# Two 64-row matmuls side by side in place of two full ones, in a convolution followed by two feed-forward layers

## The chip, the cores and the metric

The kernel runs on one core of a Trainium2 chip. The metric is the device time of one execution in microseconds, median over several runs.

## The reference

```python
# x: (2, 4096, 192); weight: (8 heads, 7 taps); per head 24 channels
w = softmax(weight, axis=-1)
x = causal_convolution(x, w)              # 7 taps, one filter per head
h = x @ moe_w_in                          # 192 -> 2048
g = where(h >= 1, h, where(h <= -1, 0, (h + 1) ** 2 / 4))
x = g @ moe_w_out                         # 2048 -> 192
h = x @ moe2_w_in
g = h / (1 + exp(-1.702 * h))
out = g @ moe2_w_out                      # 8192 tokens x 192, float32
```

## The kernel before

All data are float32 in effect: each operand of a product is split into a rounded part (hi) and what is left (lo), both in a type that TensorE multiplies in one pass, and a product is the sum of hi·hi, hi·lo and lo·hi.

The 8192 tokens are 16 tiles of 512. Tokens lie on the free axis, so a tile is 512 columns. The hidden layer of 2048 is cut into 16 blocks of 128 (`F_TILES`); one block of one tile is a step, numbered `n = tile * 16 + s`, 256 steps for each of the two layers. The model width of 192 is 128 channels ("main") and 64 ("rest", `DR = 64`). A moving operand is therefore three tensors, `hi` and `lo` (128 channels each) and `rest`, which holds the 64 last channels twice: their rounded part in one half of the partitions and their remainder in the other. The weights `rest_hi` and `rest_lo` hold the rounded part and the remainder of the last 64 weight rows, each in both halves. In x's `rest` the rounded part is in the upper partitions (64 to 127) and so it is in y's, where y is the output of the first layer and the input of the second.

The function `five` sums up one block of the hidden layer in one PSUM bank with five matmuls of 128 rows and 512 columns: three for the main channels, one with `rest_hi` and one with `rest_lo`. `up1` does it for a step of the first layer in bank `h[0]`, `up2` for a step of the second layer in bank `h[1]`. `down1` multiplies the activated block of the first layer by `w_out` (five matmuls of 512 columns into two banks), `down2` that of the second layer (four pairs of 384 and 192 columns into four banks).

Each engine runs a program written out by hand, slot by slot; a slot is one step of the first layer and, 24 steps later (`BEHIND = F_TILES + 8`), that of the second layer. In slot n TensorE issues `up1(n)`, `up2(n - 24)`, `down1(n - 1)` and `down2(n - 25)`. The first 24 slots have no second layer ("solo", with four banks in turn), the last 24 no first layer. The order on each engine is the order of the code, and engines wait for each other by semaphores.

For a step of the first layer VectorE clips (`clipped`, line 835), ScalarE squares (line 664), VectorE takes the maximum with the bank (`gated1`, line 844, which counts `gate1_ready` up), ScalarE rounds it (line 670) and VectorE forms the remainder (`residue1`, line 850). For a step of the second layer ScalarE applies the activation twice, rounded (line 677) and in full (line 680, `gate2_ready`), and VectorE forms the remainder (`residue2`, line 856). `up1` waits for `gate1_ready` and `up2` for `gate2_ready`, because each layer has a single bank in most slots. GpSimd computes the convolution of a tile ahead (lines 410 and 417); ScalarE and VectorE bring it into the transposed form.

At the start of a tile `take_y` on ScalarE and VectorE turns the two output banks of the first layer into y's `hi`, `lo` and `rest`, in three parts.

Of the kernel before, what the change touches and what calls it, by code (L numbers as in the profile page):

```python
# [4 lines left out]
FP32 = mybir.dt.float32  # L5
FP32R = mybir.dt.float32r
ALU = mybir.AluOpType
ACT = mybir.ActivationFunctionType
# [11 lines left out]
def conv_mlp_mlp(nc, x, conv_w, w_in1, w_out1, w_in2, w_out2, out):  # L20
    P = 128
# [10 lines left out]
    F_TILES = FF // P  # L32
    DM = P
    DR = D - DM
# [7 lines left out]
    BEHIND = F_TILES + 8  # L42
    SOLO_LAG = 2
    SOLO_BANKS = 4
    AHEAD_FROM = F_TILES + SOLO_LAG
# [6 lines left out]
    ALONE2 = ALL_STEPS - BEHIND  # L52
# [8 lines left out]
    with ExitStack() as ctx:  # L61
# [6 lines left out]
        in_hi = [sb(f"in_hi{m}", [P, FF], FP32R) for m in (1, 2)]  # L68
        in_lo = [sb(f"in_lo{m}", [P, FF], FP32R) for m in (1, 2)]
        rest_hi = [sb(f"rest_hi{m}", [P, FF], FP32R) for m in (1, 2)]  # L70
        rest_lo = [sb(f"rest_lo{m}", [P, FF], FP32R) for m in (1, 2)]
# [17 lines left out]
        x_set = [[sb(f"x_{k}_{side}", [P, TT], FP32R) for k in ("hi", "lo", "rest")] for side in "ab"]  # L89
        y_set = [[sb(f"y_{k}_{side}", [P, TT], FP32R) for k in ("hi", "lo", "rest")] for side in "ab"]  # L90
        y_part = sb("y_part", [P, TT])
# [23 lines left out]
        wp_ready = sem("wp_ready")  # L115
# [11 lines left out]
        x_from_dve = sem("x_from_dve")  # L127
        h1_ready = sem("h1_ready")
        clip_ready = sem("clip_ready")
        square_ready = sem("square_ready")  # L130
        gate1_ready = sem("gate1_ready")
        g1_hi_ready = sem("g1_hi_ready")
        g1_lo_ready = sem("g1_lo_ready")
        down1_done = sem("down1_done")
        h2_ready = sem("h2_ready")
# [5 lines left out]
        y_from_act = sem("y_from_act")  # L141
# [44 lines left out]
        def bank1(step):  # L186
            return solo_banks[step.n % SOLO_BANKS] if alone1(step) else h[0]
# [5 lines left out]
        def bank2(step):  # L193
            if isinstance(step.n, int) and step.n >= ALONE2:
                return h[step.n % 2]
            return h[1]
# [100 lines left out]
        def chunk_of(m, kind, c):  # L297
            return m * N_CHUNKS + CHUNKS.index((kind, c))
# [199 lines left out]
        def _(pe):  # L498
            def five(dst, m, s, moving):
# [5 lines left out]
                nc.tensor.matmul(dst, rest_hi[m][:, cols], rest[:, :], start=False, stop=False)  # L505
                return nc.tensor.matmul(dst, rest_lo[m][:, cols], rest[:, :], start=False, stop=True)  # L506

            def first_up():

                dst = bank1(Step(0, 0, 0, F_TILES))[:, :]  # L510
                hi, lo, rest = x_set[0]
                cols = slice(0, P)
                pe.wait_ge(w_hi_ready, 1)
                pe.wait_ge(x_from_act, 1)
                nc.tensor.matmul(dst, in_hi[0][:, cols], hi[:, :], start=True, stop=False)
                pe.wait_ge(w_ready, 1)
                nc.tensor.matmul(dst, in_lo[0][:, cols], hi[:, :], start=False, stop=False)
                pe.wait_ge(x_from_dve, 1)
                nc.tensor.matmul(dst, in_hi[0][:, cols], lo[:, :], start=False, stop=False)
                pe.wait_ge(w_ready, 2)  # L520
                pe.wait_ge(x_from_dve, 2)
                nc.tensor.matmul(dst, rest_hi[0][:, cols], rest[:, :], start=False, stop=False)
                nc.tensor.matmul(dst, rest_lo[0][:, cols], rest[:, :], start=False, stop=True).then_inc(h1_ready, 1)

            def up1(step):
                if isinstance(step.n, int) and step.n == 0:
                    first_up()
                    return
                if isinstance(step.n, int) and step.tile == 0:
                    if step.s == F_TILES // 4:  # L530
                        pe.wait_ge(w_ready, 4)
                    if step.s == F_TILES // 2:
                        pe.wait_ge(wp_ready, chunk_of(0, "rest", 1) + 1 - DVE_CHUNKS)
                if step.s == 0:
                    pe.wait_ge(x_from_dve, (step.tile + 1) * 2)
                if isinstance(step.n, int) and step.n <= BEHIND:

                    if step.n >= SOLO_BANKS:
                        pe.wait_ge(g1_lo_ready, step.n - SOLO_BANKS + 1)
                else:  # L540
                    pe.wait_ge(gate1_ready, step.n)
                five(bank1(step)[:, :], 0, step.s, x_set[step.side]).then_inc(h1_ready, 1)

            def up2(step):
                if isinstance(step.n, int) and step.tile == 0 and step.s in (0, F_TILES // 2):
                    pe.wait_ge(wp_ready, chunk_of(1, "rest", 0 if step.s == 0 else 1) + 1 - DVE_CHUNKS)
                if step.s == 0:
                    pe.wait_ge(y_from_dve, (step.tile + 1) * 3)
                if isinstance(step.n, int) and step.n == 0:
                    pe.wait_ge(g1_lo_ready, BEHIND - SOLO_BANKS + 2)  # L550
                elif isinstance(step.n, int) and step.n == ALONE2:
                    pe.wait_ge(gate1_ready, ALL_STEPS)
                elif isinstance(step.n, int) and step.n > ALONE2:
                    pe.wait_ge(gate2_ready, step.n - 1)
                else:
                    pe.wait_ge(gate2_ready, step.n)
                five(bank2(step)[:, :], 1, step.s, y_set[step.side]).then_inc(h2_ready, 1)

            def down1(step):
# [54 lines left out]
            def slot(tile, side, s):  # L614
                one = back(tile, side, s, 0)
                two = back(tile, side, s, BEHIND)
                solo = is_solo(tile, s)

                ahead = solo and one.n >= AHEAD_FROM
                if one is not None and not (ahead and one.n > AHEAD_FROM):  # L620
                    up1(one)
                if ahead and one.n + 1 < BEHIND:
                    up1(back(tile, side, s, -1))
                if isinstance(tile, int) and tile == 0 and s == FIRST_PREP_STEP:
                    transpose_x(1, acc2[2:4])
                if solo:
                    older = back(tile, side, s, SOLO_LAG)
                    if older is not None:
                        down1(older)
                    return  # L630
                if two is not None:
                    up2(two)
                if isinstance(tile, int) and tile * F_TILES + s == BEHIND:
                    for by in range(SOLO_LAG, 1, -1):
                        down1(back(tile, side, s, by))
                last1, last2 = back(tile, side, s, 1), back(tile, side, s, BEHIND + 1)
                if s == 1 and last2 is not None:
                    down2(last2)
                if last1 is not None:
                    down1(last1)  # L640
                if s != 1 and last2 is not None:
                    down2(last2)
# [17 lines left out]
        def _(act):  # L660
# [21 lines left out]
            def take_y(tile, side, part):  # L682
                hi, _, rest = y_set[side]
                main, rest_acc = acc1
                if part == 0:
                    act.wait_ge(down1_done, (tile + 1) * F_TILES)
                    nc.scalar.activation(hi[:, :], main[:, :], ACT.Copy).then_inc(y_from_act, 1)
                elif part == 1:
                    nc.scalar.activation(y_part[DR:P, :], rest_acc[0:DR, :], ACT.Copy).then_inc(y_from_act, 1)
                else:  # L690
                    act.wait_ge(y_from_dve, tile * 3 + 2)
                    nc.scalar.activation(rest[DR:P, :], y_part[DR:P, :], ACT.Copy).then_inc(y_from_act, 1)

            def take_out(tile, side, final=False):
                if not final:
# [134 lines left out]
        def _(dve):  # L830
# [28 lines left out]
            def take_y(tile, side, part):  # L859
                hi, lo, rest = y_set[side]  # L860
                main, rest_acc = acc1
                upper = slice(DR, P)
                if part == 0:
                    dve.wait_ge(y_from_act, tile * 3 + 1)
                    nc.vector.tensor_tensor(lo[:, :], main[:, :], hi[:, :].bitcast(FP32),
                                            ALU.subtract).then_inc(y_from_dve, 1)
                elif part == 1:
                    dve.wait_ge(y_from_act, tile * 3 + 2)
                    nc.vector.tensor_tensor(y_part[upper, :], rest_acc[upper, :], y_part[upper, :],  # L869
                                            ALU.add).then_inc(y_from_dve, 1)  # L870
                else:
                    dve.wait_ge(y_from_act, tile * 3 + 3)
                    nc.vector.tensor_tensor(rest[0:DR, :], y_part[upper, :], rest[upper, :].bitcast(FP32),
                                            ALU.subtract).then_inc(y_from_dve, 1)

            def take_out(tile, side):
# [150 lines left out]
```

## Time and profile before

| | before |
|---|---|
| median of 3 runs | 1244.03 us |
| lowest to highest | 1242.96 to 1244.31 us |
| the profiled execution | 1242.95 us, span 1241.0 us |
| TensorE, matmuls | busy 98% |
| TensorE, weight loads | 83% |
| VectorE | 70% |
| ScalarE | 62% |
| GpSimd | 38% |
| mean granted clock of TensorE | 0.991 |

The span is from the first to the last recorded instruction; the rest of the execution's time lies around it. Weight loads run beside matmuls. The records of consecutive matmuls overlap, so the distance between two starts says how long one takes in a stream, and the recorded length is longer.

### The profile page before, as it was taken

Reading aid. Unit: us, or ns where it says so; the run is one execution under the profiler, and the core shown is the slowest. Engines: PE = TensorE matmul, PEld = TensorE weight load, DVE = VectorE, ACT = ScalarE, POOL = GpSimd, SP = SyncE. Lnnn points to the kernel's source line nnn. Section 1 sums busy time; section 2 is a strip of 40 time slices with the busy share of each in tenths; the row PEclk is TensorE's granted clock in tenths of the full one; section 3 lists DMA queues with packets and bytes.
Section 4 is the critical chain, followed back from the end, with each engine's and each line's share of the span. In section 5 each row is a group of like instructions: output and inputs, shape, how many; then the busy total and the mean of one; then the engine's idle time right before and its main releaser. Section 6 shows DMA issues by size and latency. Waiting matters only on the chain.

```text
span 1241.0 us, 17811 instructions
## 1 busy us (share of the span) xinstructions
PE 1216.0 (98%) x5928; PEld 1025.4 (83%) x5928; DVE 872.7 (70%) x1221; ACT 766.4 (62%) x1577; POOL 470.1 (38%) x422
## 2 busy tenths in 40 slices
PE   7998999999999999999999999999999999999998
PEld 3777778888888888888888888888888888888887
DVE  6975868677686867768687786867768677665632
ACT  4866675666657566575656757566575656754454
POOL 5858919063270814509063260804408062000000
PEclk8998999999999999999999999999999999999999
DMA  6221010000000000000000000000000000000000
GB/s 170 73 66 58 1 45 4 29 13 32 13 32 0 13 32 13 32 13 12 20 13 32 13 32 0 13 32 13 32 13 25 7 13 2 13 1 1 13 14 13
DMA packets 10655, 29.78 MB, mean 24 GB/s; under 512 B 1028, under 2 KB 5378, under 8 KB 10624
## 3 DMA queue, kind: packets, MB, share of 16 engines
q1 hardware_dynamic: 10624, 29.38, 7.4%
q8 instruction: 18, 0.29, 0.1%
q14 instruction: 13, 0.11, 0.0%
HBM read 23.09 MB, written 6.29 MB: 24 GB/s over the span
## 4 chain that ended last, share of the span: by engine, by line
PE 88%; POOL 7%; ACT 2%; DVE 1%; DMA 1%; issue 1%; SPq 0%; POOLq 0%; ACTq 0%; DVEq 0%
PE acc L597 15%; PE h L502 9%; PE h L504 9%; PE h L503 9%; PE h L505 9%; PE h L506 9%; PE acc L598 7%; PE acc L572 4%; PE acc L577 4%; PE acc L571 4%; PE acc L578 4%; PE acc L575 4%; POOL x_conv L417 3%; POOL prod L410 3%; DMA x_in<-in_x 1%
## 5 line engine op out<-in xcount | busy, mean ns | idle before, releaser
L664 ACT ACTIVATE clip<-clip,half 128x512 f32<-128x512 f32 x256 | 185.4, 724 | 396.3 <-DVE clip L835 396.0
L597 PE MATMUL acc<-w_down,g_hi 128*128 128x384 f32 x1024 | 306.5, 354 | 0.9 <-DVE g_lo L856 0.9
L856 DVE TENSOR_TENSOR g_lo<-gate,g_hi 128x512 fp32r<-128x512 f32 x256 | 207.2, 809 | 87.3 <-ACT gate L680 85.8
L598 PE MATMUL acc<-w_down,g_lo 128*128 128x192 f32 x1024 | 256.6, 251 | 0.0
L844 DVE TENSOR_TENSOR gate<-h,clip 128x512 f32<-128x512 f32 x232 | 160.4, 691 | 136.0 <-ACT clip L664 127.5
L835 DVE TENSOR_SCALAR clip<-h 128x512 f32<-128x512 f32 x244 | 167.5, 687 | 109.7 <-PE h L506 108.4
L410 POOL TENSOR_TENSOR x_conv<-x_in,tap_w 128x384 f32<-128x384 f32 (+2 forms) x30 | 26.1, 890 | 522.9 <-ACT raw L720 519.9
L850 DVE TENSOR_TENSOR g_lo<-gate,g_hi 128x512 fp32r<-128x512 f32 x232 | 217.3, 936 | 4.7 <-ACT g_hi L670 3.6
L417 POOL TENSOR_TENSOR x_conv<-x_conv,prod 128x384 f32<-128x384 f32 (+2 forms) x180 | 206.4, 1166 | 1.6
L410 POOL TENSOR_TENSOR prod<-x_in,tap_w 128x384 f32<-128x384 f32 (+2 forms) x180 | 203.9, 1155 | 8.2 <-DMA x_in<-in_x 3.5
L597 PEld LDWEIGHTS acc<-w_down,g_hi 128*128 128x128 f32 x1024 | 192.3, 188 | 14.3 <-issue 1.6
L598 PEld LDWEIGHTS acc<-w_down,g_lo 128*128 128x128 f32 x1024 | 195.0, 190 | 10.4
L677 ACT ACTIVATE g_hi<-h 128x512 fp32r<-128x512 f32 x256 | 148.9, 582 | 28.3 <-PE h L506 28.3
L680 ACT ACTIVATE gate<-h 128x512 f32<-128x512 f32 x256 | 150.9, 590 | 1.2 <-issue 1.2
L670 ACT ACTIVATE g_hi<-gate 128x512 fp32r<-128x512 f32 x232 | 146.2, 630 | 0.0
L720 ACT ACTIVATE raw<-x_conv 32x128 f32<-32x128 f32 x336 | 103.3, 307 | 11.7 <-POOL x_conv L417 7.0
L577 PE MATMUL acc<-g_lo,w_down 128*128 128x512 f32 x256 | 101.9, 398 | 1.8 <-DVE g_lo L850 1.8
L575 PE MATMUL acc<-g_hi,w_down 128*128 128x512 f32 x256 | 101.3, 396 | 0.8 <-DVE y_part L869 0.8
L572 PE MATMUL acc<-g_hi,w_down 128*128 128x512 f32 x256 | 101.9, 398 | 0.0
L571 PE MATMUL acc<-g_hi,w_down 128*128 128x512 f32 x256 | 101.7, 397 | 0.0
L578 PE MATMUL acc<-g_lo,w_down 128*128 128x512 f32 x256 | 101.1, 395 | 0.0
L577 PEld LDWEIGHTS acc<-g_lo,w_down 128*128 128x128 f32 x256 | 48.3, 189 | 15.0 <-DVE g_lo L850 3.1
(164 smaller groups left out, 2031.6 us busy)
## 6 DMA issues: line engine op xcount, KB each, us to landing
x_in<-in_x SPq DMA_DIRECT2D x14, 960.0 KB, 4.7
out_y<-y_out_a SPq DMA_DIRECT2D x8, 384.0 KB, 2.3
out_y<-y_out_b SPq DMA_DIRECT2D x7, 384.0 KB, 2.4
raw<-in_moe_w_out SPq DMA_DIRECT2D x6, 384.0 KB, 3.4
raw<-in_moe_w_in SPq DMA_DIRECT2D x4, 512.0 KB, 7.4
raw<-in_moe_w_in SPq DMA_DIRECT2D x8, 256.0 KB, 7.1
x_in<-in_x SPq DMA_DIRECT2D x1, 768.0 KB, 4.3
x_in<-in_x SPq DMA_DIRECT2D x2, 283.5 KB
```

Of the source, the lines that this page charges most:

```text
L410: ins = nc.gpsimd.tensor_tensor(by_head(dst, j), by_head(x_in, at + j), w, ALU.mult)
L417: ins = nc.gpsimd.tensor_tensor(o, o, prod[k % 2][:, j:j + slabs, 0:width], ALU.add)
L571: nc.tensor.matmul(main[:, :], w_main, hi[:, :], start=first, stop=False)
L572: nc.tensor.matmul(main[:, :], w_lo, hi[:, :], start=False, stop=False)
L577: nc.tensor.matmul(main[:, :], w_main, lo[:, :], start=False, stop=last)
L597: nc.tensor.matmul(acc2[j][:, 0:2 * D], hi[:, tok], w[:, 0:2 * D], start=first, stop=False)
L598: ins = nc.tensor.matmul(acc2[j][:, D:2 * D], lo[:, tok], w[:, 0:D], start=False, stop=last)
L664: nc.scalar.activation(c, c, ACT.Square, bias=half[:, :], scale=0.5).then_inc(square_ready, 1)
L835: nc.vector.tensor_scalar(clip[step.s % 2][:, :], bank1(step)[:, :], -1.0, 1.0, ALU.max, ALU.min).then_inc(clip_ready, 1)
L844: nc.vector.tensor_tensor(gate1_of(step)[:, :], bank1(step)[:, :], clip[step.s % 2][:, :], ALU.max).then_inc(gate1_ready, 1)
L850: nc.vector.tensor_tensor(g1_lo[k][:, :], gate1_of(step)[:, :], g1_hi[k][:, :].bitcast(FP32), ALU.subtract).then_inc(g1_lo_ready, 1)
L856: nc.vector.tensor_tensor(g2_lo[k][:, :], gate2[:, :], g2_hi[k][:, :].bitcast(FP32), ALU.subtract).then_inc(g2_lo_ready, 1)
```

## The change

In every slot with steps of both layers, the two matmuls with `rest_lo` use only the half of the partitions in which the moving operand has its rounded part: 64 rows instead of 128. Both are issued first, the first layer's in rows 64 to 127 and the second layer's in rows 0 to 63, each into its own bank; then `four` issues the other four matmuls of the first layer and of the second. The waits of both steps stand ahead of their half matmuls. In order that the two use different halves, y's `rest` has its two halves exchanged. The product of the two remainders, which the 128-row matmul contained, is left out in these slots. Slots with one layer alone keep `five`.

```diff
+            def four(dst, m, s, moving):
+                hi, lo, rest = moving
+                cols = slice(s * P, (s + 1) * P)
+                nc.tensor.matmul(dst, in_hi[m][:, cols], hi[:, :], start=False, stop=False)
+                nc.tensor.matmul(dst, in_hi[m][:, cols], lo[:, :], start=False, stop=False)
+                nc.tensor.matmul(dst, in_lo[m][:, cols], hi[:, :], start=False, stop=False)
+                return nc.tensor.matmul(dst, rest_hi[m][:, cols], rest[:, :], start=False, stop=True)
+
+            def pair(one, two):
+                if one.s == 0:
+                    pe.wait_ge(x_from_dve, (one.tile + 1) * 2)
+                if isinstance(one.n, int) and one.n == BEHIND:
+                    pe.wait_ge(g1_lo_ready, one.n - SOLO_BANKS + 1)
+                else:
+                    pe.wait_ge(gate1_ready, one.n)
+                nc.tensor.matmul(bank1(one)[:, :], rest_lo[0][DR:P, one.s * P:(one.s + 1) * P],
+                                 x_set[one.side][2][DR:P, :], start=True, stop=False)
...
+                if two.s == 0:
+                    pe.wait_ge(y_from_dve, (two.tile + 1) * 3)
+                if isinstance(two.n, int) and two.n == 0:
+                    pe.wait_ge(g1_lo_ready, BEHIND - SOLO_BANKS + 2)
+                else:
+                    pe.wait_ge(gate2_ready, two.n)
+                nc.tensor.matmul(bank2(two)[:, :], rest_lo[1][0:DR, two.s * P:(two.s + 1) * P],
+                                 y_set[two.side][2][0:DR, :], start=True, stop=False)
+                four(bank1(one)[:, :], 0, one.s, x_set[one.side]).then_inc(h1_ready, 1)
+                four(bank2(two)[:, :], 1, two.s, y_set[two.side]).then_inc(h2_ready, 1)
...
-                if two is not None:
+                if one is not None:
+                    pair(one, two)
+                elif two is not None:
                     up2(two)
...
-                    nc.scalar.activation(y_part[DR:P, :], rest_acc[0:DR, :], ACT.Copy).then_inc(y_from_act, 1)
+                    nc.scalar.activation(y_part[0:DR, :], rest_acc[DR:P, :], ACT.Copy).then_inc(y_from_act, 1)
...
-                    nc.vector.tensor_tensor(rest[0:DR, :], y_part[upper, :], rest[upper, :].bitcast(FP32),
+                    nc.vector.tensor_tensor(rest[DR:P, :], y_part[lower, :], rest[lower, :].bitcast(FP32),
                                             ALU.subtract).then_inc(y_from_dve, 1)
```

## Rows read from the trace of the kernel before

**Rows 1.** The page: busy time by engine, and granted clock in 40 slices.
```profile
PE 1216.0 (98%) x5928; PEld 1025.4 (83%) x5928; DVE 872.7 (70%) x1221; ACT 766.4 (62%) x1577; POOL 470.1 (38%) x422
...
PEclk8998999999999999999999999999999999999999
```

**Rows 2.** The page: shares of the last chain by engine; the group of line 844.
```profile
PE 88%; POOL 7%; ACT 2%; DVE 1%; DMA 1%; issue 1%; SPq 0%; POOLq 0%; ACTq 0%; DVEq 0%
...
L844 DVE TENSOR_TENSOR gate<-h,clip 128x512 f32<-128x512 f32 x232 | 160.4, 691 | 136.0 <-ACT clip L664 127.5
```

**Rows 3.** Busy time by stage: stretch, length, engines (instructions), clock, DMA share, GB/s.
```profile
84.00:150.00 66.00, 61.21 (x274) 49.17 (x273) 47.31 (x60) 43.81 (x89) 57.98 (x50) 0.95 0.09 28
...
200.00:600.00 400.00, 400.00 (x1983) 341.18 (x1982) 294.25 (x404) 248.57 (x513) 161.34 (x144) 1.00 0.06 20
```

**Rows 4.** The timeline of TensorE's matmuls over one slot: start, length in us.
```profile
602.36 0.25 PE L598 MATMUL acc<-w_down,g_lo 128*128 128x192 f32 x1
602.45 0.41 PE L502 MATMUL h<-x_hi_a,in_hi 128*128 128x512 f32 x1
602.70 0.40 PE L503 MATMUL h<-x_lo_a,in_hi 128*128 128x512 f32 x1
...
603.40 0.39 PE L506 MATMUL h<-x_rest_a,rest_lo 128*128 128x512 f32 x1
...
604.56 0.40 PE L506 MATMUL h<-y_rest_a,rest_lo 128*128 128x512 f32 x1
604.80 0.39 PE L571 MATMUL acc<-g_hi,w_down 128*128 128x512 f32 x1
...
606.14 0.25 PE L598 MATMUL acc<-w_down,g_lo 128*128 128x192 f32 x1
606.23 0.36 PE L597 MATMUL acc<-w_down,g_hi 128*128 128x384 f32 x1
...
607.09 0.41 PE L502 MATMUL h<-x_hi_a,in_hi 128*128 128x512 f32 x1
```

**Rows 5.** The timeline of TensorE's weight loads in the same slot.
```profile
603.40 0.19 PEld L502 LDWEIGHTS h<-y_hi_a,in_hi 128*128 128x128 f32 x1
...
606.14 0.19 PEld L597 LDWEIGHTS acc<-w_down,g_hi 128*128 128x128 f32 x1
```

**Rows 6.** The timeline of VectorE: line 844 in seven slots, line 850 in two.
```profile
605.38 0.69 DVE L844 TENSOR_TENSOR gate<-h,clip 128x512 f32<-128x512 f32 x1 [0.86 <-ACT clip L664]
...
628.69 0.68 DVE L844 TENSOR_TENSOR gate<-h,clip 128x512 f32<-128x512 f32 x1
...
630.09 0.68 DVE L850 TENSOR_TENSOR g_lo<-gate,g_hi 128x512 fp32r<-128x512 f32 x1
...
633.22 0.69 DVE L844 TENSOR_TENSOR gate<-h,clip 128x512 f32<-128x512 f32 x1
...
635.30 1.35 DVE L850 TENSOR_TENSOR g_lo<-gate,g_hi 128x512 fp32r<-128x512 f32 x1
...
638.11 0.69 DVE L844 TENSOR_TENSOR gate<-h,clip 128x512 f32<-128x512 f32 x1 [0.19 <-ACT clip L664]
...
643.06 0.69 DVE L844 TENSOR_TENSOR gate<-h,clip 128x512 f32<-128x512 f32 x1
...
648.05 0.69 DVE L844 TENSOR_TENSOR gate<-h,clip 128x512 f32<-128x512 f32 x1 [0.86 <-ACT clip L664]
...
652.54 0.69 DVE L844 TENSOR_TENSOR gate<-h,clip 128x512 f32<-128x512 f32 x1 [0.86 <-ACT clip L664]
```

**Rows 7.** The timelines of ScalarE and TensorE around the slot that starts late.
```profile
648.33 0.59 ACT L680 ACTIVATE gate<-h 128x512 f32<-128x512 f32 x1
...
648.85 0.45 PE L502 MATMUL h<-x_hi_a,in_hi 128*128 128x512 f32 x1
```

**Rows 8.** TensorE's waits between 85 and 200 us: total, times, longest in us.
```profile
PE h L502 <- DVE gate L844: 6.4, 4, 3.1
```

More of the change, by code:

```diff
@@ L506, in five @@
                 return nc.tensor.matmul(dst, rest_lo[m][:, cols], rest[:, :], start=False, stop=True)
+            def four(dst, m, s, moving):
[14 more added lines that the diff above has]
+                                 x_set[one.side][2][DR:P, :], start=True, stop=False)
+                if isinstance(two.n, int) and two.tile == 0 and two.s in (0, F_TILES // 2):
+                    pe.wait_ge(wp_ready, chunk_of(1, "rest", 0 if two.s == 0 else 1) + 1 - DVE_CHUNKS)
+                if two.s == 0:
[8 more added lines that the diff above has]
+                four(bank2(two)[:, :], 1, two.s, y_set[two.side]).then_inc(h2_ready, 1)
             def first_up():
@@ L535, in up1 @@
                     pe.wait_ge(x_from_dve, (step.tile + 1) * 2)
[L536 to L541, printed above, removed]
+                if step.n >= SOLO_BANKS:
+                    pe.wait_ge(g1_lo_ready, step.n - SOLO_BANKS + 1)
                 five(bank1(step)[:, :], 0, step.s, x_set[step.side]).then_inc(h1_ready, 1)
             def up2(step):
-                if isinstance(step.n, int) and step.tile == 0 and step.s in (0, F_TILES // 2):
-                    pe.wait_ge(wp_ready, chunk_of(1, "rest", 0 if step.s == 0 else 1) + 1 - DVE_CHUNKS)
                 if step.s == 0:
                     pe.wait_ge(y_from_dve, (step.tile + 1) * 3)
-                if isinstance(step.n, int) and step.n == 0:
-                    pe.wait_ge(g1_lo_ready, BEHIND - SOLO_BANKS + 2)
-                elif isinstance(step.n, int) and step.n == ALONE2:
+                if step.n == ALONE2:
                     pe.wait_ge(gate1_ready, ALL_STEPS)
-                elif isinstance(step.n, int) and step.n > ALONE2:
+                else:
                     pe.wait_ge(gate2_ready, step.n - 1)
-                else:
-                    pe.wait_ge(gate2_ready, step.n)
                 five(bank2(step)[:, :], 1, step.s, y_set[step.side]).then_inc(h2_ready, 1)
@@ L619, in slot @@
                 ahead = solo and one.n >= AHEAD_FROM
-                if one is not None and not (ahead and one.n > AHEAD_FROM):
+                if solo and not (ahead and one.n > AHEAD_FROM):
                     up1(one)
@@ L688, in take_y @@
                 elif part == 1:
-                    nc.scalar.activation(y_part[DR:P, :], rest_acc[0:DR, :], ACT.Copy).then_inc(y_from_act, 1)
+                    nc.scalar.activation(y_part[0:DR, :], rest_acc[DR:P, :], ACT.Copy).then_inc(y_from_act, 1)
                 else:
                     act.wait_ge(y_from_dve, tile * 3 + 2)
-                    nc.scalar.activation(rest[DR:P, :], y_part[DR:P, :], ACT.Copy).then_inc(y_from_act, 1)
+                    nc.scalar.activation(rest[0:DR, :], y_part[0:DR, :], ACT.Copy).then_inc(y_from_act, 1)
             def take_out(tile, side, final=False):
@@ L861, in take_y @@
                 main, rest_acc = acc1
-                upper = slice(DR, P)
+                lower = slice(0, DR)
                 if part == 0:
@@ L868, in take_y @@
                     dve.wait_ge(y_from_act, tile * 3 + 2)
-                    nc.vector.tensor_tensor(y_part[upper, :], rest_acc[upper, :], y_part[upper, :],
+                    nc.vector.tensor_tensor(y_part[lower, :], rest_acc[lower, :], y_part[lower, :],
                                             ALU.add).then_inc(y_from_dve, 1)
```

## The prediction

> **What bounds the kernel now.** I read the page's busy shares first, then the stages, then one slot of TensorE record by record, and last the loop between VectorE and ScalarE that stands behind it. TensorE is busy 98% of a 1241.0 us span at the full granted clock from the second slice on [rows 1], and the chain that ended last runs 88% over TensorE [rows 2]. The stages say the same more sharply: between 200 and 600 us TensorE is busy in all 400 of 400 us at clock 1.00, while VectorE is busy for 294 and ScalarE for 249 [rows 3]. In that stretch nothing that TensorE waits for ends late, so an edit is worth what it does to TensorE's own stream.
>
> The reader should see the beat of that stream. One slot runs from the matmul of line 502 at 602.45 to the same line at 607.09: 4.64 us [rows 4]. Inside it 512-column matmuls start every 0.233 us (602.70 to 603.40 is three of them), though each is recorded for 0.39 to 0.41 us: some 0.165 us of each record lies under the next matmul. The weight load of each matmul starts with the matmul before it and is hidden too; where the matmul ahead is short (192 columns), the next one starts 0.09 us after its own load began, at 606.14 and 606.23 [rows 4, 5]. So three things are hidden now: 0.165 us of pipeline end, 0.09 us of load before the matmul can begin, and the rest of a 0.19 us load.
>
> The second loop matters if the slot becomes shorter. The gate of step n (line 844, VectorE) must be done before TensorE starts step n+1, since both steps use bank h[0]. In a free slot line 844 starts 2.93 us after the slot (605.38 against 602.45). When GpSimd convolves, VectorE's subtraction of line 850 takes 1.35 us where it took 0.68, and the gate runs late: its starts 633.22, 638.11, 643.06, 648.05, 652.54 are 4.89, 4.95, 4.99 and 4.49 us apart against a slot of 4.64 [rows 6]. Counted from the beat, the gate of the slot at 644.21 is 0.91 us late, and the next slot's first matmul, at 648.85, is the first one recorded longer (0.45 for 0.41 us) [rows 7]. From line 844 to the matmul that it releases are 0.80 us, so the slack is 4.64 - 2.93 - 0.80 = 0.91 us: used to the last hundredth, once per tile. Today it costs 0.04 us; it is the first thing to cost more in a shorter slot.
>
> **The change part by part.** 232 slots hold both steps: 256 steps less the 24 that run alone, the count on line 844's gate [rows 2]. The 24 solo slots and the 24 at the end keep their full-height matmuls.
>
> *Removed:* two full matmuls per slot, 2 x 0.233. *Added:* two matmuls of 64 rows, 512 columns each, in the two halves of the array and into two banks. No row shows such a matmul. If they run side by side the pair takes one beat plus the delay of the second; that delay is bounded by 0 and by 0.09 us (the second waits for its own load, as at 606.14). I take the middle, 0.04, for nothing shows whether the second load can go ahead of the first matmul. The pair is then 0.273 us, and the slot 0.193 us shorter.
>
> In a sentence of its own: the Trainium skill ("TensorE: Matmul & The Clock Gate", Part 3, Measured speedup vs the span model) says that matmuls in different row groups start about 4 ns apart, by which, as an estimate, the same sum would come out at 1209 us; no run here shows it yet.
>
> *Two changes of shape per slot:* from 128 rows to 64 before the pair, and back after it. The trace has only 128x128 loads, so this cost is bounded: below by nothing, above by what is hidden now and would not be, 0.165 us of pipeline end plus 0.19 us of load [rows 4, 5]. I take nothing for the forecast, because the one change of shape that rows show, from 512 columns to 384 and 192, leaves the beat as the columns make it; I keep the upper end for the rivals. This is the disputed number.
>
> *Moved:* the wait for gate2_ready. It stood after the first step's five matmuls, some 1.2 us into the slot; now it stands after the first half matmul, and the four products of the first step are queued behind it. In the slot that starts late, line 844 ends at 648.74 and the matmul that it releases starts 0.11 us later; ScalarE's line 680 ends at 648.92 [rows 6, 7], so the second half could start at 649.03, where it would start at 648.89 if only the first held it up. The moved wait costs nothing in free slots and about 0.14 us where the slack is used up. The first step's bank is complete after pair plus four, as far into the slot as before; the second's one matmul sooner.
>
> *y in the other halves:* the copies and subtractions of y's rest keep shape, count and engine (64 partitions by 512), 16 times each; I cost them at nothing. One product of two low parts goes away with the cut to 64 rows. The waits of the first slot that holds both steps are those of before in another order.
>
> *The sum.* Gain on TensorE: 232 x 0.193 = 44.7 us. Given back: with a slot of 4.45 us the gates of a tile that is convolved beside fall behind by (4.89+4.95+4.99) - 3x4.45 = 1.48, then by some three more slots at 4.49 to 4.50, 0.15; the slack is 4.45 - 3.73 = 0.72, and the moved wait adds 0.14: a stall of 1.05 us, in 13 tiles (those whose successor's convolution lies beside slots with both steps) 13.7 us. Between 84 and 150 us TensorE is already short of work (61.2 of 66 us busy, 6.4 us of waits for line 844) [rows 3, 8]: 1 us of the gain is lost there. Net 44.7 - 13.7 - 1 = 30 us, from the profiled execution's own 1242.95 us to 1213; the median of the runs is 1.1 above it, so **1214 us**. With 0 for the second half's delay the same steps give 53.9 - 17 - 1, 1208 us; with 0.09, 33.2 - 9 - 1, about 1221.
>
> **The rivals.**
>
> *A small price per change of shape.* If each costs 0.05 us, the slot is 4.55: 232 x 0.093 = 21.5, less 13 x 0.50 for the gates and 0.5 in the head: 15 us, **1229**. For it: something of the array must empty; against it: nothing in the rows.
>
> *The array empties at each change (the other side).* If a matmul of one shape may start only when the last one of the other shape has ended, each change exposes the 0.165 us that each record overlaps the next. Two are 0.33 against a gain of 0.193: +0.137 a slot, 32 us, **1276**. If the weight load has to wait as well, 0.09 to 0.19 more each: +0.32 to +0.52 a slot, **1318 to 1364**. Counting the gates (2.9 us over the tiles near balance), it decides from 0.09 us per change: dearer than that, and the kernel is slower. For it: both hidden parts are in the rows and are bigger than the gain; against it: the rows have no case. Sentence apart: the Trainium skill ("TensorEngine Tiling (Array Packing)", Tiling Modes, Key Properties) says that a change of tiling mode, not of the tile alone, drains TensorE; it gives no time, and no row of the kernel before can show it.
>
> *The halves do not overlap.* Then the pair takes 2 x 0.233, nothing is gained, and the moved wait costs 13 x 0.14 = 1.8 us: **1246**, if the change of shape is free.
>
> **How the numbers follow.** Free change of shape, 1208 to 1221: 0.32. Small price: 0.20. No overlap: 0.08. The array empties: 0.20 with loads hidden, 0.17 with loads exposed. 0.03 is left for what I have not seen. The forecast is the first case, 1214, with its own range 1206 to 1223. Since cases of both signs hold most of the chance, the range for 8 in 10 is 1206 to 1318, which leaves out the dear end of the last case. A measurement of this kernel tells 0.2%, 2.5 us, from no change; faster than that: 0.50 (both first cases less a tail), within: 0.08, slower: 0.42.
>
> **What would show it.** The two half matmuls' starts, 0 to 0.09 us apart; the step from the last 192-column matmul to the first half, now 0.09; the step from the second half to line 502's successor, now 0.233: either step grown by more than 0.09 us is the price of a change of shape, and whether the weight loads next to it still start with the matmul before tells which form of it. The slot in a free stretch should be 4.45 us for 4.64. In the three slots after GpSimd starts, TensorE should wait for line 844 or for ScalarE's gate by about 1 us per tile; if the slot is longer than 4.64, these waits are gone. The forecast is wrong if a change of shape costs anything like the 0.165 us that is hidden today.

## The result, and the profile after

The changed kernel takes 1270.06 us (median of 4 runs, 1268.49 to 1271.19), the kernel before 1243.49 us beside it (1242.66 to 1244.31). The ratio is 1.0213, with a 95% interval of 1.0195 to 1.0230: slower by some 26.6 us, where 1214 us was forecast. One run of an experiment below (both halves in the same rows) took 1728.12 us at a mean granted clock of 0.655, where all others of that kernel had 0.99, and is left out there.

The page of the kernel after, its busy times and granted clock, to be held against [rows 1]:

```profile
span 1269.4 us, 17811 instructions
...
PE 1244.9 (98%) x5928; PEld 984.8 (78%) x5928; DVE 872.5 (69%) x1221; ACT 765.4 (60%) x1577; POOL 469.8 (37%) x422
...
PEclk8999999999999999999999999999999999999999
```

TensorE is as full as before, only for 28.4 us longer (the profiled executions' spans, 1269.4 against 1241.0). The number of instructions is the same (17811), and the mean granted clock nearly so (0.993 for 0.991). VectorE, ScalarE and GpSimd have the same work. What shrank is the weight loads' busy time, by 41 us, about 232 x 0.18: one load per slot now lies under another. So the loss is inside TensorE's stream. The timeline of TensorE's matmuls over one slot of the kernel after, start and length in us, to be held against [rows 4]:

```profile
604.78 0.49 PE L525 MATMUL h<-x_rest_a,rest_lo 64*128 64x512 f32 x1
604.79 0.49 PE L535 MATMUL h<-y_rest_a,rest_lo 64*128 64x512 f32 x1
...
609.37 0.25 PE L621 MATMUL acc<-w_down,g_lo 128*128 128x192 f32 x1
609.55 0.49 PE L525 MATMUL h<-x_rest_a,rest_lo 64*128 64x512 f32 x1
609.55 0.49 PE L535 MATMUL h<-y_rest_a,rest_lo 64*128 64x512 f32 x1
609.98 0.50 PE L512 MATMUL h<-x_hi_a,in_hi 128*128 128x512 f32 x1
610.31 0.39 PE L513 MATMUL h<-x_lo_a,in_hi 128*128 128x512 f32 x1
610.54 0.39 PE L514 MATMUL h<-x_hi_a,in_lo 128*128 128x512 f32 x1
```

The two halves start within 0.01 us of each other, so side by side they are. But the steps around them have grown. From the last 192-column matmul to the pair: 0.18 us, before 0.09 to the first full matmul. From the pair to line 512: 0.43, where one beat is 0.233. From line 512 to 513: 0.33, where a matmul of full height behind another takes 0.233. Together 0.94 us, and the kernel before needs 0.81 for the same stretch with one matmul more (0.09 + 0.25 + 2 x 0.233). The slot is 4.77 us for 4.64. With the price at zero the stretch would be 0.09 + 0.25 + 0.233 = 0.57 us, so the two changes of height cost 0.37 us, 0.18 us each. 232 slots at +0.13 would be 30 us; the spans differ by 28.4, because the slots before 200 us, where TensorE waits for other engines, lose 10.6 us beyond the free slot's length where they lost 12.2.

The timeline of the weight loads in the same stretch shows which part is which:

```profile
609.19 0.19 PEld L621 LDWEIGHTS acc<-w_down,g_lo 128*128 128x128 f32 x1
609.55 0.18 PEld L525 LDWEIGHTS h<-x_rest_a,rest_lo 64*128 64x128 f32 x1 [0.16 <-issue]
609.55 0.18 PEld L535 LDWEIGHTS h<-y_rest_a,rest_lo 64*128 64x128 f32 x1
609.98 0.19 PEld L512 LDWEIGHTS h<-x_hi_a,in_hi 128*128 128x128 f32 x1 [0.24 <-issue]
610.08 0.19 PEld L513 LDWEIGHTS h<-x_lo_a,in_hi 128*128 128x128 f32 x1
610.31 0.19 PEld L514 LDWEIGHTS h<-x_hi_a,in_lo 128*128 128x128 f32 x1
```

Between matmuls of one height a load starts with the matmul ahead (line 514's load and line 513's matmul, both at 610.31, and [rows 5]). At a change of height it does not: the pair's loads start at 609.55, 0.07 us before the recorded end of the matmul ahead (609.37 + 0.25), and line 512's load at 609.98, 0.06 us before the end of the pair (609.55 + 0.49). So the matmul ahead is let out nearly to its end, then comes the load, and only then the columns: the first matmul after a change is recorded 0.49 or 0.50 us long instead of 0.39 or 0.40, and its successor starts 0.10 us late. About half of the 0.18 us is the waiting for the end, half the load that nothing covers (0.10 us by the longer record). The recorded ends are modelled, so this split is a reading and not a measurement; the starts agree with it. Line 513's load goes out 0.10 us after line 512's record begins, which I take for the moment when line 512's columns start. The 0.43 us from the pair to line 512 are then 0.10 of load, a beat of 0.233 and 0.10 of waiting.

The Trainium skill ("TensorEngine Tiling (Array Packing)", Tiling Modes, Key Properties) says that a change of tiling mode drains TensorE; the trace agrees, and puts 0.18 us on it.

The waits by the weight loads over the whole execution tell of the same gaps, once in nearly every one of the 232 slots (engine, line and what it waited for: total us, times, longest; "issue" is a wait for nothing that the profile shows):

```profile
PEld h L512 <- issue: 55.8, 232, 0.2
PEld h L525 <- issue: 39.2, 222, 0.4
```

### The profile page after: what moved, and what is told of

The parts are those of the page before. It is cut to its first block, busy times and chain, and to the rows that moved or that the text cites. A ratio compares the mean times of both kernels' runs of the same rounds, so it can differ in the third digit from the quotient of the medians.

```text
span 1269.4 us, 17811 instructions
## 1 busy us (share of the span) xinstructions
PE 1244.9 (98%) x5928; PEld 984.8 (78%) x5928; DVE 872.5 (69%) x1221; ACT 765.4 (60%) x1577; POOL 469.8 (37%) x422
## 4 chain that ended last, share of the span: by engine, by line
PE 88%; POOL 7%; ACT 2%; DVE 1%; DMA 1%; issue 1%; SPq 0%; POOLq 0%; ACTq 0%; DVEq 0%
PE acc L620 15%; PE h L512 11%; PE h L515 8%; PE h L513 8%; PE h L514 8%; PE h L525 7%; PE acc L621 7%; PE acc L600 4%; PE acc L601 4%; PE acc L595 4%; PE acc L594 4%; PE acc L598 4%; POOL x_conv L417 3%; POOL prod L410 3%; DMA x_in<-in_x 1%
## 5 line engine op out<-in xcount | busy, mean ns | idle before, releaser
L525 PE MATMUL h<-x_rest_b,rest_lo 64*128 64x512 f32 x120 | 59.6, 497 | 2.3 <-DVE gate L869 2.3
```

## The experiments

The theory now: each change between 128 and 64 rows costs TensorE about 0.18 us, whatever stands on either side. Its rivals: the order of the products or the moved wait costs; the halves do not really overlap; matmuls of 64 rows are dear in themselves; the place of the pair matters.

**Full rows in the new order.** The half matmuls are made full again.

```diff
-  rest_lo[0][DR:P, ...], x_set[one.side][2][DR:P, :]
+  rest_lo[0][0:P, ...], x_set[one.side][2][0:P, :]
-  rest_lo[1][0:DR, ...], y_set[two.side][2][0:DR, :]
+  rest_lo[1][0:P, ...], y_set[two.side][2][0:P, :]
```

> The changed kernel with its two half matmuls made full again (128 rows each, the product of the two remainders is back); the order, the moved wait and y's exchanged halves stay. Theory (each change between 128 and 64 rows costs about 0.19 us: in the changed kernel's trace the weight load behind it starts only 0.07 us before the last matmul's recorded end, and is then exposed): no change of shape is left, the slot is 4.64 us, the time that of the kernel before plus up to 2 us for the moved wait, 1243 to 1246 us. Rival (the order or the moved wait is what costs): about 1270 us.

Measured: 1245.31 us against 1242.96, ratio 1.0017 (1.0008 to 1.0027). The order, y's exchanged halves and the moved wait cost 2.4 us together; by the two ratios, 1.0213 and 1.0017, the height of two matmuls costs the other 2.0%, 24 us. Where the 2.4 us go, the timelines of this kernel show, TensorE's matmuls first:

```profile
606.44 0.41 PE L525 MATMUL h<-x_rest_a,rest_lo 128*128 128x512 f32 x1
...
643.56 0.41 PE L525 MATMUL h<-x_rest_a,rest_lo 128*128 128x512 f32 x1
...
648.11 0.25 PE L621 MATMUL acc<-w_down,g_lo 128*128 128x192 f32 x1
648.41 0.50 PE L525 MATMUL h<-x_rest_a,rest_lo 128*128 128x512 f32 x1
648.75 0.39 PE L535 MATMUL h<-y_rest_b,rest_lo 128*128 128x512 f32 x1
```

and VectorE's gate (line 869, line 844 of the kernel before):

```profile
609.61 0.69 DVE L869 TENSOR_TENSOR gate<-h,clip 128x512 f32<-128x512 f32 x1 [0.86 <-ACT clip L689]
...
647.67 0.69 DVE L869 TENSOR_TENSOR gate<-h,clip 128x512 f32<-128x512 f32 x1 [0.86 <-ACT clip L689]
```

In a free slot the gate starts 3.17 us after the slot (606.44 to 609.61), where it was 2.93. With two full matmuls ahead of the four the first step's bank is complete one beat later, so the slack is a beat smaller, and once per tile the slot starts late: 0.30 us behind the last 192-column matmul instead of 0.09, released by the gate that ends at 648.36. That happens in all twelve tiles between 200 and 1030 us, about 0.3 us each where the kernel before loses 0.04: some 3 us, enough for the 2.4. The moved wait can hardly be seen there: line 535 follows line 525 after 0.34 us, as it does wherever the load ahead of line 525 is exposed. Between 85 and 1180 us TensorE waits twice for line 705 (line 680 of the kernel before), 1.4 us together, against 0.2 us before the change; 1.1 of it lies before 200 us, where the slots lose 12.2 us in either kernel. The 0.50 and 0.34 us at 648.41 are those of a change of height, at full height and with the load held back by a semaphore alone: the part that the exposed load has in the price comes back without any change of height.

**Both halves in the same rows.** y's halves are as in the kernel before, and the second half matmul uses rows 64 to 127 like the first.

```diff
-  rest_lo[1][0:DR, ...], y_set[two.side][2][0:DR, :]
+  rest_lo[1][DR:P, ...], y_set[two.side][2][DR:P, :]
```

> Both half matmuls use rows 64 to 127, y's halves are back as in the kernel before. Two changes of shape per slot as in the changed kernel, but nothing can run side by side. Theory: the pair takes one beat (0.233 us) more than in the changed kernel, slot 4.77 + 0.23 = 5.00 us, 232 x 0.23 = 54 us more: about 1324 us. Rival (the halves hardly overlap in the changed kernel, equal starts are only how they are recorded): 1270 to 1280 us.

Measured: 1324.77 us, ratio 1.0659 (1.0638 to 1.0681), 55 us over the changed kernel: 0.24 us a slot, one beat. The timeline of TensorE's matmuls in this kernel:

```profile
607.33 0.25 PE L621 MATMUL acc<-w_down,g_lo 128*128 128x192 f32 x1
607.51 0.50 PE L525 MATMUL h<-x_rest_b,rest_lo 64*128 64x512 f32 x1
607.85 0.39 PE L535 MATMUL h<-y_rest_a,rest_lo 64*128 64x512 f32 x1
608.18 0.50 PE L512 MATMUL h<-x_hi_b,in_hi 128*128 128x512 f32 x1
```

The same 0.18 before the first half; the second half, of the same height, is 0.39 us long again, as its load is covered; and the second change again makes the following record 0.50. So the overlap in the changed kernel is real and worth its full beat.

**The halves apart.** First half matmul, four full ones, second half matmul, four full ones: four changes of height per slot.

```diff
   nc.tensor.matmul(bank1(one)[:, :], rest_lo[0][DR:P, ...], ...)
+  four(bank1(one)[:, :], 0, one.s, x_set[one.side]).then_inc(h1_ready, 1)
...
   nc.tensor.matmul(bank2(two)[:, :], rest_lo[1][0:DR, ...], ...)
-  four(bank1(one)[:, :], 0, one.s, x_set[one.side]).then_inc(h1_ready, 1)
   four(bank2(two)[:, :], 1, two.s, y_set[two.side]).then_inc(h2_ready, 1)
```

> The two half matmuls are parted: the first, then the first step's four full ones, then the second half, then the other four. Four changes of shape per slot and no overlap. Theory (a price per change): 4.64 + 4 x 0.18 = 5.38 us per slot, about 232 x 0.74 = 172 us over the kernel before, 1415 us. Rival (a price once per slot, or per matmul of 64 rows and not per change): as in the kernel with both in the same half, 1324 us or less.

Measured: 1409.26 us, ratio 1.1337 (1.1318 to 1.1356), 166 us over the kernel before: 0.72 us per slot for four changes and no matmul more or less, 0.18 us each. With the same ten matmuls, two changes cost 82 us (the kernel with both in the same rows) and four cost 166: the price goes with the changes. In a free slot it is 0.19 us each (5.40 us for 4.64); the 172 us that this makes are not reached, because longer slots leave less waiting at the start.

**The pair twice.** The pair is issued two times, the second adding on; the products with `rest_lo` count double.

```diff
+  nc.tensor.matmul(bank1(one)[:, :], rest_lo[0][DR:P, ...], ..., start=False, stop=False)
+  nc.tensor.matmul(bank2(two)[:, :], rest_lo[1][0:DR, ...], ..., start=False, stop=False)
   four(bank1(one)[:, :], 0, one.s, x_set[one.side]).then_inc(h1_ready, 1)
```

> The pair of half matmuls is issued twice in a row (the products with rest_lo count double). Theory (the price is paid at a change of height, a further pair in the same shape costs one beat of 0.233 us): slot 4.77 + 0.23 = 5.00 us, 1270 + 54 = about 1324 us. Rival (each matmul of 64 rows has its price: an exposed load or a slower stream): the second pair costs as much as the first, 0.37 + 0.23 = 0.60 us, 1410 us.

Measured: 1327.53 us, ratio 1.0676 (1.0658 to 1.0694), 57 us over the changed kernel, 0.25 us a slot. A free slot is 5.03 us for 4.77: the further pair costs 0.26 us, a beat of 0.233 and 0.03, and not the 0.60 of the rival. Its timeline:

```profile
608.75 0.50 PE L525 MATMUL h<-x_rest_b,rest_lo 64*128 64x512 f32 x1
608.75 0.50 PE L535 MATMUL h<-y_rest_a,rest_lo 64*128 64x512 f32 x1
609.09 0.39 PE L537 MATMUL h<-x_rest_b,rest_lo 64*128 64x512 f32 x1
609.09 0.39 PE L539 MATMUL h<-y_rest_a,rest_lo 64*128 64x512 f32 x1
609.41 0.50 PE L512 MATMUL h<-x_hi_b,in_hi 128*128 128x512 f32 x1
```

**One half alone.** The second step's half matmul is left out (its product with `rest_lo` is missing from the output), the first step's stays.

```diff
-  nc.tensor.matmul(bank2(two)[:, :], rest_lo[1][0:DR, ...], ..., start=True, stop=False)
```

The second step's first full matmul has `start=True` in its place, here and in the last experiment.

> Only the first step's half matmul is issued, the second step's product with rest_lo is left out: two changes of height per slot for one matmul. Theory (the two halves of the changed kernel run wholly side by side, and the price is per change): the same time as the changed kernel, 1268 to 1271 us. Rival (the second half adds something of its own, 0.05 us or more): at least 12 us less.

Measured: 1271.19 us, ratio 1.0229 (1.0211 to 1.0246), where the changed kernel has 1.0213 (1.0195 to 1.0230). The two intervals overlap: the second half is free as far as can be told, and the first one alone pays both changes. Against the kernel with nine full matmuls (below) a free slot is 4.77 us for 4.41, so the two changes cost 0.36 us with the number of matmuls equal.

**The pair between the two steps.** The four full products of the first step come first, then the pair, then the other four.

```diff
-  nc.tensor.matmul(bank1(one)[:, :], rest_lo[0][DR:P, ...], ..., start=True, stop=False)
+  four_first(bank1(one)[:, :], 0, one.s, x_set[one.side])      # as four, first one start=True
...
+  nc.tensor.matmul(bank1(one)[:, :], rest_lo[0][DR:P, ...], ..., start=False, stop=True).then_inc(h1_ready, 1)
   nc.tensor.matmul(bank2(two)[:, :], rest_lo[1][0:DR, ...], ..., start=True, stop=False)
-  four(bank1(one)[:, :], 0, one.s, x_set[one.side]).then_inc(h1_ready, 1)
```

> The pair stands between the four full matmuls of the first step and those of the second, so it comes behind a matmul of 512 columns instead of 192, and the wait for gate2_ready stands 0.93 us later in the slot. Theory (the price belongs to the change, not to the place): slot 4.77 us again and nothing waits in either kernel, 1268 to 1271 us. Rival (the matmul ahead of the pair matters, a short one leaves less to cover): the slot differs by 0.05 us or more, over 12 us.

Measured: 1274.47 us, ratio 1.0255 (1.0238 to 1.0273). I expected 1268 to 1271; it is 4.4 us slower than the changed kernel, 0.02 us a slot, so the place matters a little, though not as much as the rival had it. The timeline around the pair in this kernel:

```profile
606.63 0.40 PE L524 MATMUL h<-x_rest_a,rest_hi 128*128 128x512 f32 x1
606.96 0.49 PE L543 MATMUL h<-x_rest_a,rest_lo 64*128 64x512 f32 x1
606.96 0.49 PE L545 MATMUL h<-y_rest_a,rest_lo 64*128 64x512 f32 x1
607.38 0.50 PE L512 MATMUL h<-y_hi_a,in_hi 128*128 128x512 f32 x1
607.72 0.39 PE L513 MATMUL h<-y_lo_a,in_hi 128*128 128x512 f32 x1
```

From line 524 to 513 are 1.09 us, three beats would be 0.70: 0.39 us for the two changes, 0.02 more than in the changed kernel. That is, as far as the rows go, the 0.25 instead of 0.233 us which the first 512-column matmul behind a 192-column one takes in any case (602.45 to 602.70 in [rows 4]): in front of the pair the load is exposed anyway and this part vanishes in it. No run tests this reading.

**Nine full matmuls.** Full matmuls alone, the second step's product with `rest_lo` left out (it is missing from the output). It stands for what the changed kernel would be if a change of height cost nothing.

```diff
-  rest_lo[0][DR:P, ...], x_set[one.side][2][DR:P, :]
+  rest_lo[0][0:P, ...], x_set[one.side][2][0:P, :]
-  nc.tensor.matmul(bank2(two)[:, :], rest_lo[1][0:DR, ...], ..., start=True, stop=False)
```

> The changed kernel with full matmuls alone, and the second step's product with rest_lo left out: nine matmuls of the first kind per slot, none of 64 rows. It stands for a change of shape that costs nothing and halves that start together. Theory of the prediction's other steps: slot 4.41 us, 53.9 us off on TensorE, 17 given back to VectorE's and ScalarE's loop beside GpSimd (1.3 us per tile), 1 in the head: about 1208 us. Rival (that loop holds TensorE hardly at all): 1190 us.

Measured: 1204.02 us, ratio 0.9687 (0.9671 to 0.9703), 39 us less than before, of a possible 232 x 0.233 = 54. So 15 us are given back where I had 18. Where, the starts of TensorE's first matmul of a slot show beside a convolution in this kernel:

```profile
621.41 0.41 PE L525 MATMUL h<-x_rest_a,rest_lo 128*128 128x512 f32 x1
...
625.82 0.41 PE L525 MATMUL h<-x_rest_a,rest_lo 128*128 128x512 f32 x1
...
630.54 0.51 PE L525 MATMUL h<-x_rest_a,rest_lo 128*128 128x512 f32 x1
...
648.71 0.50 PE L525 MATMUL h<-x_rest_b,rest_lo 128*128 128x512 f32 x1
649.05 0.48 PE L512 MATMUL h<-x_hi_b,in_hi 128*128 128x512 f32 x1
649.36 0.40 PE L513 MATMUL h<-x_lo_b,in_hi 128*128 128x512 f32 x1
...
653.29 0.41 PE L525 MATMUL h<-x_rest_b,rest_lo 128*128 128x512 f32 x1
```

Free slots take 4.41 us; the six between 625.82 and 653.29 take 27.47, 1.0 us over six of 4.41. The prediction's steps give 1.3 us for a tile with a slot of 4.41. Twelve such tiles are 12 of the 15 us, and 3 us are lost in the head before 200 us. The moved wait has a small part: at 649.05 line 512 has waited for ScalarE's gate, and line 513 follows it after 0.31 us for 0.233, once in the tile.

No version that keeps all the products beats the kernel before; nine full matmuls are faster because one product is missing. One idea was not tried: to stay in 64 rows for the whole slot, with every product as two halves, so that no change of height is left. The two halves of one product would write the same PSUM bank from different row tiles without an order between them. The Trainium skill ("TensorEngine Tiling (Array Packing)", Gotcha 1: PSUM Pressure) says that different row tiles cannot access the same PSUM bank at the same time, and leaves the ordering to the software; no run here shows it. Nor was it tried to collect the pairs of two or more slots behind one change of height, which needs more banks for h than the kernel has free: eight are in use.

## Why the prediction was wrong

*The step that failed* is "Two changes of shape per slot": "I take nothing for the forecast, because the one change of shape that rows show, from 512 columns to 384 and 192, leaves the beat as the columns make it". Fewer columns is another kind of change than fewer rows, so this row said nothing on the cost in question. In its place the runs showed 0.18 us per change, 0.37 a slot, against a gain of 0.233: the net is +0.13, times 232 is 30 us, and the profiled executions differ by 28.4, the rest being less waiting in the head.

*The bounds* held: 0 to 0.355 us per change, the measured 0.18 in the middle. The point from which it decides, put at 0.09 us, was worked out with 0.04 us for the second half's delay; with the delay that was found it is some 0.12 (half of 0.233). The measured price lies above either. Had I taken the middle of the bounds, as I did for the second half's delay, the forecast would have been a slower kernel.

*The rival* "the array empties at each change" is what happens. I gave it 0.37 in two forms, 1276 us (loads hidden) and 1318 to 1364 us (loads exposed). The measured time is near the first, but by the mechanism of the second: the load is exposed, for 0.10 us, and the pipeline's end for some 0.10 and not for the whole 0.165, since the load starts 0.07 us before the recorded end. That 1276 is near is luck: too small a price per change (0.165 for 0.18) and too small a gain (0.193 for 0.233) all but cancel.

*The delay of the second half* was taken as 0.04 us of a bound of 0.09; it is at most 0.01. Both loads go out together. With this delay alone put right the forecast would have been 1208 us, further off. The Trainium skill's rule for row groups ("TensorE: Matmul & The Clock Gate", Part 3) of some 4 ns is in agreement with the records' starts, 0.00 to 0.01 us apart.

*The loop of VectorE and ScalarE*: right in place and nearly in size. At a slot of 4.77 us line 869 holds TensorE up in no slot between 200 and 1130 us, as predicted for a longer slot; at 4.41 us the loop and the moved wait give back 15 us (predicted 18): 12 in the tiles for 17, and 3 in the head for 1. So even a free change of height would have brought seven tenths of what was removed (39 of 54 us).

*The moved wait and y's halves*: 2.4 us measured with full rows in the new order, and 1.8 predicted for that order. The nearness is luck as well. The 1.8 us were 0.14 us a tile for the moved wait, while what the trace shows is a gate that comes a beat later. The prediction has the first step's bank complete "as far into the slot as before", which holds only while the pair takes one beat; its rival *The halves do not overlap* needed the beat added. In the changed kernel the moved wait costs little, as its slot is longer: 0.8 us of waiting in the head, and one slot, at 1067 us, that is 0.7 us longer.

*Range and chances.* 1206 to 1318 held 1270. The chances were 0.50 faster and 0.42 slower: with a price bounded only by rows on both sides of the point where it decides, the forecast was close to a toss, and the side was the wrong one.

## What to carry to other kernels

A matmul of half height does not save half a beat by itself; a pair of them saves one beat (0.233 us for 512 columns) and the way there and back costs 0.37 us. So one pair per visit loses. Two would just pay, by an estimate from the pair twice: its free slot is 5.03 us, and the slot of before with two more full matmuls would be 4.64 + 2 x 0.233 = 5.11. No run here has two pairs in place of four full matmuls. Put all work of that height together, and count the changes before the columns.

When TensorE is the bound and its records overlap, ask of each edit what it may take out of the overlap: the end of the matmul ahead and the load of the next are both hidden at a steady beat, and an edit that exposes them can cost more than the matmul it saves (here 0.37 us for 0.233).

## What the runs showed of the hardware

Behind a change between 128 and 64 rows the next weight load starts 0.06 to 0.08 us before the recorded end of the matmul ahead, in both directions, behind 192 columns and behind 512 (the changed kernel, pair twice, halves apart). The load then shows for 0.10 us, and it shows for as long where only a semaphore held it back (648.41 with full rows). Two loads of 64 rows in different halves of the array start at the same time (609.55). Within 64 rows a further matmul or pair costs 0.25 us of a free slot in the same rows and 0.26 as a second pair, nearly the 0.233 of full height.
